# Fused agent attention with two expert layers: weight splits at other places in the program, and the negated rounding of twelve slots on GpSimd

**Profiler page.** How to read it: one execution, slowest core, us unless ns; L and a number is a source line. 1 busy time by engine, 2 the same in 40 slices (tenths; PEclk the granted TensorE clock), 3 DMA queues, 4 the chain that set the end, 5 groups by cost and what they waited for, 6 DMA issues and landing times.

```text
span 1214.1 us, 15864 instructions
## 1 busy us (share of the span) xinstructions
PE 1183.7 (97%) x4609; PEld 806.2 (66%) x4609; DVE 1068.9 (88%) x1131; ACT 1086.4 (89%) x1337; POOL 647.8 (53%) x508
## 2 busy tenths in 40 slices
PE   8877899999999999999999999999999999999998
PEld 3666666666666666666666666666666666666665
DVE  2698999999999999999999999999999999999940
ACT  4497999999999999999999999999999999999963
POOL 0022465566556556655655565565566556556565
PEclk9888999999999999999999999999999999999999
DMA  8954434334433433343343343334333433433430
GB/s 303 346 149 118 98 94 105 96 100 98 98 99 96 105 97 98 97 97 100 95 105 97 98 97 97 98 96 105 96 98 97 97 97 97 105 97 98 98 82 16
DMA packets 68803, 132.41 MB, mean 109 GB/s; under 512 B 7784, under 2 KB 64936, under 8 KB 66856
## 3 DMA queue, kind: packets, MB, share of 16 engines
q0 software_dynamic: 29952, 51.13, 23.8%
q1 hardware_dynamic: 38824, 80.95, 17.9%
HBM read 23.42 MB, written 6.39 MB: 25 GB/s over the span
## 4 chain that ended last, share of the span: by engine, by line
PE 89%; DVE 4%; ACT 3%; issue 2%; DMA 1%; POOL 0%; SPq 0%; ACTq 0%; DVEq 0%; POOLq 0%
PE acc L552 27%; PE acc L494 13%; PE hid L524 7%; PE hid L525 7%; PE hid L526 7%; PE hid L478 7%; PE hid L479 7%; PE acc L499 4%; PE acc L497 3%; PE acc L496 3%; PE acc L412 1%; DVE work L832 1%; PE hid L388 1%; ACT work L631 1%; DVE work L814 1%
## 5 line engine op out<-in xcount | busy, mean ns | idle before, releaser
L876 POOL TENSOR_TENSOR work<-work 128x960 f32<-128x960 f32 x208 | 371.5, 1786 | 183.9 <-DVE work L832 91.6
L552 PE MATMUL acc<-work,wout_sb 128*128 128x480 f32 x832 | 368.3, 565 | 0.0
L881 POOL DMA_DIRECT2D g_lo<-g_neg x208 | 182.7, 879 | 328.0 <-DMA g_lo<-work 314.3
L802 DVE TENSOR_TENSOR work<-work,hid 128x960 f32<-128x960 f32 x208 | 239.0, 1149 | 40.4 <-ACT work L631 37.3
L832 DVE SCALAR_TENSOR_TENSOR work<-work,coef 128x960 f32<-128x960 f32 x208 | 257.4, 1237 | 16.2 <-ACT work L659 16.2
L814 DVE SCALAR_TENSOR_TENSOR work<-work,coef_den 128x960 f32<-128x960 f32 x208 | 263.3, 1266 | 0.0
L807 DVE SCALAR_TENSOR_TENSOR work<-work,coef,hid 128x960 f32<-128x960 f32 x208 | 252.5, 1214 | 6.5
L656 ACT ACTIVATE work<-hid 128x960 f32<-128x960 f32 x208 | 205.2, 987 | 43.1 <-PE hid L526 42.9
L478 PE MATMUL hid<-q_att,aw_hi 113*128 113x480 f32 x416 | 224.1, 539 | 6.6 <-DVE work L807 6.6
L552 PEld LDWEIGHTS acc<-work,wout_sb 128*128 128x128 f32 x832 | 157.0, 189 | 102.4 <-issue 89.0
L631 ACT ACTIVATE work<-hid,coef 128x960 f32<-128x960 f32 x208 | 224.9, 1081 | 0.0
(11 more groups left out here) (103 smaller groups left out, 1161.8 us busy)
## 6 DMA issues: line engine op xcount, KB each, us to landing
g_lo<-work SPq DMA_DIRECT2D x208, 240.0 KB, 2.2
g_lo<-g_neg POOLq DMA_DIRECT2D x208, 240.0 KB, 3.2
outT<-y_out SPq DMA_DIRECT2D x26, 240.0 KB, 2.0
work<-v SPq DMA_DIRECT2D x6, 1024.0 KB, 6.9
work<-qT SPq DMA_DIRECT2D x12, 480.0 KB, 3.8
work<-kT SPq DMA_DIRECT2D x5, 1024.0 KB, 5.3
w_in_sb<-w_in SPq DMA_DIRECT2D x2, 1024.0 KB, 12.8
wout_sb<-w_out SPq DMA_DIRECT2D x2, 1024.0 KB, 10.2
```

The costliest lines, as they stand in the source:

```text
L552: mm = nc.tensor.matmul(acc2[:, 0:TILE], wout2_sb[:, 2 * po + c, :], rbuf[:, (j - LAG_OUT2) % R_BUFS, c, :], start=(po == 0 and c == 0), s ...
L802: nc.vector.tensor_tensor(u, u, h, ALU.mult).then_inc(v_ready, 1)
L876: nc.gpsimd.tensor_tensor(r, r, r, ALU.mult).then_inc(sq_ready, 1)
```

**Old kernel.**

| | before |
|---|---|
| time, median of 3 (lowest, highest) | 1215.57 us (1214.53, 1215.62) |
| profiled execution: time, span | 1216.22 us, 1214.1 us |
| busy share TensorE, VectorE, ScalarE, GpSimd | 97%, 88%, 89%, 53% |
| TensorE busy in 60:80, 80:100, 100:110, 110:130 | 12.77, 19.64, 5.30, 17.87 us |
| granted clock of TensorE in 100:110; in 140 to 300 | 0.74; 1.00 |
| GpSimd square L876, 128x960, mean | 1786 ns |
| VectorE L802 and L807 (one operand in PSUM), mean | 1149, 1214 ns |
| VectorE L814 and L832 (operands in SBUF alone), mean | 1266, 1237 ns |
| first w_out: DMA issued; first w_in2: issued, us to landing | 43.60; 45.02, 11.2 |
| start of VectorE's L802 of slots 0, 1, 2, 3, 4, 5, 6, 7, 8 | 58.57, 62.02, 67.26, 74.42, 79.28, 84.16, 88.90, 96.04, 105.71 |

**Reference program.**

```python
def sm(a, b):
    s = scale * (a @ b.transpose(0, 2, 1))
    e = np.exp(s - s.max(-1, keepdims=True))
    return e / (e.sum(-1, keepdims=True) + 1e-09)
x = sm(q, agents) @ (sm(agents, k) @ v)          # 12480 tokens, 49 agents, width 128
# first expert layer, d_ff 2048
h = x @ w_in
P = a[0] + a[1] * h + a[2] * h**2 + a[3] * h**3
Q = 1.0 + np.abs(b[0]) * np.abs(h) + np.abs(b[1]) * h**2
x = (P / (Q + 1e-06)) @ w_out
# second expert layer, d_ff 2048
r = np.maximum(x @ w_in2, 0.0)
out = (s * (r * r) + b2) @ w_out2
```

**Patch.** The split of the first w_out (rounding and its negative on ScalarE, remainder on GpSimd) moves from slot 2 to before ScalarE's copies of `aw_hi` and before GpSimd's slot 0. ScalarE's rounding of w_in2 moves from slot 6 to slot 0; its remainder on GpSimd moves from slot 7 to slots 1 and 2, in two halves, each after a wait on `u_ready`. `g_neg` of pairs 0 to 11 is made by GpSimd and no longer by ScalarE.

```diff
--- before.py
+++ after.py
@@ -83,7 +83,7 @@
 Q_BUFS = 4
 R_BUFS = 4
 G_BUFS = 4
-W1_SPLIT_SLOT = 2
+W2_SPLIT_SLOT = 1
 WORK = (U_BUFS + Y_BUFS + Q_BUFS + R_BUFS) * 2 * TILE
 V_END = V_RING * VC * D
 ST_END = V_END + ST_BUFS * KHALF
@@ -216,7 +216,7 @@
         h1_ready, y_ready, u_ready = sem("h1_ready"), sem("y_ready"), sem("u_ready")
         v_ready, w_ready, den1_ready = sem("v_ready"), sem("w_ready"), sem("den1_ready")
         ln_ready, inv_ready, g_ready, out1_done = sem("ln_ready"), sem("inv_ready"), sem("g_ready"), sem("out1_done")
-        gneg_ready, lo_begun = [sem("gneg_by_vector"), sem("gneg_by_scalar")], sem("lo_begun")
+        gneg_ready, lo_begun = [sem("gneg_by_vector"), sem("gneg_by_scalar"), sem("gneg_by_pool")], sem("lo_begun")
         g_copied = [sem(f"g_copied{i}") for i in range(G_BUFS)]
         glo_ready = [sem(f"glo_ready{i}") for i in range(G_BUFS)]
         wout1_hi_ready, wout1_neg_hi_ready, wout1_neg_lo_ready = sem("wout1_hi_ready"), sem("wout1_neg_hi_ready"), sem("wout1_neg_lo_ready")
@@ -265,14 +265,14 @@
 
             n = first - lag
             if n < NEG_ALONE:
-                return gneg_ready[1], n + 1
+                return gneg_ready[2], n + 1
             done = tile(lag, 0) * (PAIRS // 2) + (j - lag) % PAIRS // 2 + 1
             if (j - lag) % 2 == 0:
                 return gneg_ready[0], done - NEG_ALONE // 2
-            return gneg_ready[1], done + NEG_ALONE // 2
-
-        def neg_by_scalar(first, j):
-            return first - LAG_NEG < NEG_ALONE or (j - LAG_NEG) % 2 == 1
+            return gneg_ready[1], done - NEG_ALONE // 2
+
+        def neg_engine(first, j):
+            return 2 if first - LAG_NEG < NEG_ALONE else (j - LAG_NEG) % 2
 
         def runs(first, lag):
 
@@ -513,7 +513,7 @@
                         mm.then_inc(colsum_ready, 1)
                 if first == LAG_HID2:
                     pe.wait_ge(win2_hi_ready, 1)
-                    pe.wait_ge(win2_lo_ready, 1)
+                    pe.wait_ge(win2_lo_ready, 2)
                     pe.wait_ge(qs_copied, Q_STEPS)
                 pm, par = (j - LAG_HID2) % PAIRS, (j - LAG_HID2) % BODY // PAIRS
                 x_hi, x_lo = x1_hi[:, par, :], x1_lo[:, par, :]
@@ -609,6 +609,10 @@
             act.wait_ge(consts_ready, 5)
             act.wait_ge(v_used, VCHUNKS + 1)
             nc.scalar.activation(av_sb[LO_ROW:STACK, :], acc1[LO_ROW:STACK, 0:D], ACT.Copy).then_inc(av_odd, 1)
+            act.wait_ge(wout1_landed, 16)
+            nc.scalar.activation(wout1_hi[:], wout1_odd, ACT.Copy).then_inc(wout1_hi_ready, 1)
+            act.wait_ge(wout1_hi_ready, 1)
+            nc.scalar.activation(wout1_neg_hi[:], wout1_hi[:].bitcast(F32), ACT.Copy, scale=-1.0).then_inc(wout1_neg_hi_ready, 1)
             for c in range(4):
                 act.wait_ge(aw_ready, c + 1)
                 nc.scalar.activation(aw_hi[:, c * BANK:(c + 1) * BANK], aw_banks[c], ACT.Copy).then_inc(aw_hi_ready, 1)
@@ -639,7 +643,7 @@
                     nc.scalar.activation(x1_hi[:, par, :], acc1[:, 0:TILE], ACT.Copy).then_inc(x1_hi_ready, 1)
                 if p == Q_TURN_SLOT and next_tile:
                     q_take(tile(0, 2), 1 - parity)
-                if runs(first, LAG_NEG) and neg_by_scalar(first, j):
+                if runs(first, LAG_NEG) and neg_engine(first, j) == 1:
                     act.wait_ge(g_ready, at(1 - LAG_NEG))
                     if first >= LAG_NEG + G_BUFS:
                         act.wait_ge(out1_done, at(1 - LAG_NEG - G_BUFS))
@@ -661,12 +665,7 @@
                     q_exp(tile(0, 2), tile(0, 1))
                 if first < Q_STEPS:
                     q_copy(first)
-                if first == W1_SPLIT_SLOT:
-                    act.wait_ge(wout1_landed, 16)
-                    nc.scalar.activation(wout1_hi[:], wout1_odd, ACT.Copy).then_inc(wout1_hi_ready, 1)
-                    act.wait_ge(wout1_hi_ready, 1)
-                    nc.scalar.activation(wout1_neg_hi[:], wout1_hi[:].bitcast(F32), ACT.Copy, scale=-1.0).then_inc(wout1_neg_hi_ready, 1)
-                if first == 6:
+                if first == 0:
                     act.wait_ge(win2_landed, 16)
                     nc.scalar.activation(win2_hi[:], w_in2_sb[:], ACT.Copy).then_inc(win2_hi_ready, 1)
                 if runs(first, LAG_OUT2) and last_of_tile(j, LAG_OUT2):
@@ -787,7 +786,7 @@
                 p = j % PAIRS
                 next_tile = first // PAIRS + 1 < TILES
 
-                if runs(first, LAG_NEG) and not neg_by_scalar(first, j):
+                if runs(first, LAG_NEG) and neg_engine(first, j) == 0:
                     gb = (j - LAG_NEG) % G_BUFS
                     dve.wait_ge(g_ready, at(1 - LAG_NEG))
                     if first >= LAG_NEG + G_BUFS:
@@ -861,6 +860,8 @@
 
             q_divide(1)
             q_rest(1)
+            pool.wait_ge(wout1_hi_ready, 1)
+            nc.gpsimd.tensor_tensor(wout1_neg_lo[:], wout1_hi[:].bitcast(F32), wout1_odd, ALU.subtract).then_inc(wout1_neg_lo_ready, 1)
 
             def slot(at, at2, tile, first, j):
                 p = j % PAIRS
@@ -869,11 +870,24 @@
                     r = rbuf[:, (j - LAG_SQ) % R_BUFS]
                     pool.wait_ge(relu_ready, at(1 - LAG_SQ))
                     if first <= SLOTS:
-                        if neg_by_scalar(first, j):
+                        if neg_engine(first, j) == 1:
                             pool.wait_ge(g_ready, at(-1))
                         else:
                             pool.wait_ge(*neg_made(tile, first, j, LAG_NEG))
                     nc.gpsimd.tensor_tensor(r, r, r, ALU.mult).then_inc(sq_ready, 1)
+                if W2_SPLIT_SLOT <= first < W2_SPLIT_SLOT + 2:
+                    half = slice((first - W2_SPLIT_SLOT) * FF // 2, (first - W2_SPLIT_SLOT + 1) * FF // 2)
+                    pool.wait_ge(win2_hi_ready, 1)
+                    pool.wait_ge(u_ready, at(1))
+                    nc.gpsimd.tensor_tensor(win2_lo[:, half], w_in2_sb[:, half], win2_hi[:, half].bitcast(F32),
+                                            ALU.subtract).then_inc(win2_lo_ready, 1)
+                if runs(first, LAG_NEG) and neg_engine(first, j) == 2:
+                    gb = (j - LAG_NEG) % G_BUFS
+                    pool.wait_ge(g_ready, at(1 - LAG_NEG))
+                    if first >= LAG_NEG + G_BUFS:
+                        pool.wait_ge(out1_done, at(1 - LAG_NEG - G_BUFS))
+                    nc.gpsimd.tensor_scalar(g_neg[:, gb, :], ubuf[:, (j - LAG_NEG) % U_BUFS, 1, :], -1.0, None,
+                                            ALU.mult).then_inc(gneg_ready[2], 1)
                 if runs(first, LAG_NEG):
                     gb = (j - LAG_NEG) % G_BUFS
                     pool.wait_ge(g_copied[gb], ring_count(tile, j, LAG_NEG))
@@ -884,12 +898,6 @@
                     q_divide(tile(0, 2))
                 if p == Q_SUM_SLOT + 1 and next_tile:
                     q_rest(tile(0, 2))
-                if first == W1_SPLIT_SLOT:
-                    pool.wait_ge(wout1_hi_ready, 1)
-                    nc.gpsimd.tensor_tensor(wout1_neg_lo[:], wout1_hi[:].bitcast(F32), wout1_odd, ALU.subtract).then_inc(wout1_neg_lo_ready, 1)
-                if first == 7:
-                    pool.wait_ge(win2_hi_ready, 1)
-                    nc.gpsimd.tensor_tensor(win2_lo[:], w_in2_sb[:], win2_hi[:].bitcast(F32), ALU.subtract).then_inc(win2_lo_ready, 1)
                 if runs(first, LAG_OUT1) and last_of_tile(j, LAG_OUT1):
                     par = (j - LAG_OUT1) % BODY // PAIRS
                     pool.wait_ge(x1_ready, tile(LAG_OUT1, 1))
```

**Outcome.** New time over old: 0.998, so close to no change.

| | before | after |
|---|---|---|
| time, median of 20 (lowest, highest) | 1215.74 us (1211.93, 1220.66) | 1213.97 us (1211.14, 1216.75) |
| ratio to before, 95% interval | | 0.998 (0.9971 to 0.999) |
| span of the profiled execution | 1214.1 us | 1213.8 us |
| GpSimd busy in 60:140 | 24.98 us | 40.07 us |

The kernel is about 2 us faster, where 9.5 was forecast. The gaps of the earlier trace rows did go, and something else took most of the time back. First the timeline of the kernel after, for VectorE, ScalarE and GpSimd (start, duration, engine, line, operation, idle before and releaser); L801, L813, L831 are the L802, L814, L832 of before.

What follows compares the result with a forecast made beforehand. TensorE was taken to set the pace from slot 13, VectorE (about 4.75 us a slot) before it. Gain 12.0 us (10.0 stops, 2 ScalarE relief) less 2.5 loss, net 9.5: 1206.0 us, between 1202.5 and 1210.0.

Steps and rivals of the forecast that it cites:

- 8.2 for the splits (10.0 less 0.6 and 1.2): VectorE's three stops go, 10.0 us; less 0.6 for w_in2's rounding in slot 0 and 1.2 for a held-up all-SBUF operation.
- 1.3 for the rounding (2.0 less 0.7): Negated rounding off ScalarE gains some 2 us over slots 8 to 13, less 0.7 for a later g_neg.
- TensorE's pace before slot 13: Slots 0 to 12: TensorE starves only when VectorE stops, so time saved there reaches the end nearly whole; 10.0 us.
- the remainder of w_in2: GpSimd's 4.85 us operation stretches VectorE's all-SBUF operation to 6.29 us where its mean is 1.24; 5.05 us to regain.
- the split of w_out: Done on ScalarE, it leaves VectorE idle for 2.51 us, which moving it would remove.
- the rounding of w_in2 in slot 6: Done on ScalarE, it leaves VectorE idle for 2.47 us, which moving it would remove.
- The prologue: Before slot 0: w_out splits end at 53.3 us, first copy of aw_hi 1.0 us late, which the next copies take up.
- The rounding of w_in2 in slot 0: On ScalarE in slot 0 it takes 1.90 us and costs 0.6 after ScalarE's slack.
- The halves of the w_in2 remainder in slots 1 and 2: GpSimd's halves, 2.43 us each, run beside VectorE's PSUM operations; in slot 2 up to 2.4 lost, counted at 1.2.
- The relief of ScalarE, 2 us in slots 8 to 13: Negated rounding leaving ScalarE frees about 0.5 us a slot, worth some 2 us where ScalarE has no gap.
- A later g_neg delays g_lo, in the slack of TensorE; I add 0.7.: GpSimd's later g_neg delays g_lo within TensorE's slack; a loss of 0.7 us was added.
- The strongest way to slower: Twelve GpSimd roundings, about 0.9 us each, and both halves hold up VectorE's all-SBUF operations: 10.8 + 4.9 us, 1221 us; slower 0.04.

**Why the prediction was wrong.**

The main cause of the measured outcome: the moved splits gained 6.3 us, and the negated rounding on GpSimd gave 4.8 of them back. With ScalarE making g_neg again and all splits moved the kernel took 1209.16 us; the whole change took 1213.97. What costs is not GpSimd's work by itself but that g_neg comes from it: with GpSimd doing the same twelve operations to a place that nobody reads, and ScalarE making g_neg, the kernel took 1207.44 us. The trace shows how: two DMAs hang on the rounding in one program order. Rounding 1.48 us, copying DMA 2.2, about 0.6 until GpSimd goes on, issue of the adding DMA 0.9, then the next rounding: 5.19 us a turn, against 4.57 for a VectorE slot without query work and 4.84 for the mean of slots 8 to 12. TensorE's waits for g_lo between 60 and 140 us were 9.9 us in the whole change and 1.9 with the splits alone. That it is the order in one program, and not the slower rounding alone (1.48 us for ScalarE's 0.60), is read from this chain; no run gave the copying DMA an earlier start.

The forecast of a gain of 9.5 us was made of 8.2 for the splits (10.0 less 0.6 and 1.2) and 1.3 for the rounding (2.0 less 0.7). Measured were 6.3 for the first, and a loss of 4.8 for the second.

Point by point:

- **TensorE's pace before slot 13.** The prediction took the time saved on VectorE to reach the end nearly whole. For the remainder of w_in2 that was right: 5.05 us forecast, 5.0 found from slot 7 to 8 with the splits alone. For the split of w_out nearly: of the 2.51 us gap 0.48 stayed with the splits alone, and 0.45 was paid before it, net 1.6 by slot 3. For the rounding of w_in2 in slot 6 it was wrong: 2.47 forecast, 0.4 found, because TensorE at about 4.7 us of work a slot reaches the turning of the query weights late, and ScalarE waits 1.56 us for it. A term 2 us too large, in a step that failed in this one place.
- **The prologue.** The prediction made the first copy of aw_hi 1.0 us late by the two splits before it, and had the next copies take that up. w_out landed in time for the split to start at 50.89 us. The first copy was 0.74 us later than before, of which 0.46 was there before the split; slot 0 began 0.42 later, so the split cost it nothing. The rounding of w_in2 in slot 0 cost 0.46 us by slot 1 (0.6 forecast). Right in mechanism.
- **The halves of the w_in2 remainder in slots 1 and 2.** The second half took 3.32 us on GpSimd and not 2.37; VectorE's operation L831 (all operands in SBUF) had begun 0.12 us before it and kept its 1.21. So the 1.2 us set aside for VectorE was not lost there, and the delay fell on the first g_neg, which stands behind the half on GpSimd.
- **The relief of ScalarE, 2 us in slots 8 to 13.** It was put down to ScalarE having no gap there, which the trace of before doesn't bear out throughout: ScalarE was idle for 0.77 us before 115.93. The relief exists all the same, and is rather smaller: with GpSimd rounding only pairs 3 to 8 the kernel took 1207.20 us, 2.0 less than with all on ScalarE (intervals that overlap), and from slot 8 to 12 the changed kernel gained 1.4 us on the one before, where the splits alone gained nothing.
- **"A later g_neg delays g_lo, in the slack of TensorE; I add 0.7."** This is the step that failed. It took the rounding for a delay paid once. In GpSimd's program it is a term of a loop longer than a slot, so the delay grows: from 0.09 us after the start of VectorE's slot for pair 5 to 1.9 for pair 9. The slack carried the six turns of pairs 3 to 8 without a loss; what it did not carry were the ends. They cost about 4.1 us (pairs 0 to 2, behind the half of w_in2) and 2.7 us (pairs 9 to 11, where two query operations and x_lo, the remainder of the first layer's output, join on GpSimd). Whether twelve turns would have cost anything without that other work at the ends was not tested. The term was 0.7, the measure is 4.8, plus the 2 us of relief that it swallowed.
- **The strongest way to slower** was put as contention with VectorE, twelve roundings and both halves holding up its all-SBUF operations, for 1221 us. Contention does occur, but with the drift and not by itself: VectorE's operation L813 (L814 of before), with all its operands in SBUF, averaged 1294 ns for 1266 before, 5.8 us over 208, in slots 2 to 4 and 12 to 14. The loop pushes GpSimd's other operations and its rounding under L813 (1.87 and 2.28 us early, 3.03, 2.22 and 2.53 late, for 1.21). With the twelve roundings made for nobody, which do not drift, L813 stays at 1.21 but for one of 1.56. In the slots where the lead falls, by 2.9 and by 3.6 us, L813 is 1.7 and 4.15 us longer in all, and TensorE waits up to 3.35 and 2.90 us for g_lo at the same time. So the loop may cost as much through VectorE as through TensorE; how the 4.8 us divide was not separated.

The Trainium skill, "SBUF — State Buffer", section "SBUF: two separate sides", says that GpSimd and a VectorE operation with two SBUF inputs exclude each other for the whole instruction, whoever starts first. For GpSimd's two-input operations the traces agree on the exclusion: in the kernel before, 4.85 us of GpSimd made a 1.24 us operation last 6.29. On who goes first they are divided. At 67 us of the kernel after, VectorE began 0.12 us first, kept its 1.21 us, and GpSimd's operation took 3.32 us for 2.37. But the record of the 6.29 us starts at 99.49 and GpSimd's at 99.90, and there VectorE was the one that waited. For the negated rounding, with one input, the exclusion doesn't hold throughout. The timeline of the kernel after:

```profile
92.16 1.71 POOL L889 TENSOR_SCALAR g_neg<-work 128x480 fp32r<-128x480 f32 x1
...
93.05 1.21 DVE L813 SCALAR_TENSOR_TENSOR work<-work,coef_den 128x960 f32<-128x960 f32 x1
```

Here the two overlap and L813 takes its usual 1.21; the one at 75.56 ran beside an L813 of 1.87.

**What to carry to other kernels.**

Before an operation moves to an engine that also issues DMAs, add up its program order as a loop: the operation, the DMA that waits for it, the wait for landing, the next issue. If that turn is longer than the slot, the delay grows from slot to slot, and slack decides after how many it shows; here giving the engine only the DMAs, with the operation on another engine, took 4.8 us off. Then look at what else queues on it at the first and the last slot of the stretch, as it was there that the time went, and measure the parts of a combined change alone: here one half hid the other.

**What the runs showed of the hardware that was not expected.**

- GpSimd's negated rounding of 128x480 took 1.40 to 1.49 us (records up to 1.75 begin some 0.25 us before the end of the DMA issue ahead of them), nearly as long as its 128x960 square (1.79) and over three times VectorE's 0.41 for the same operation. The Trainium skill, "GPSIMD Engine Reference", section "Engine selection", calls one-input operations on GpSimd roughly line-rate; the measurement decides.
- Between a DMA's landing and the issue that GpSimd makes on it lay about 0.6 us each time (in the kernel after 93.89 + 2.21 = 96.10, issue at 96.69), as long as ScalarE's whole rounding.
- A lead can still be lost long after, by how two engines happen to meet: at slot 36 of the changed kernel VectorE's own g_neg fell under two GpSimd operations and took 2.37 us for 0.41. The lead over the kernel before went from 1.75 us to nothing and came back to 0.87 only. The timeline of the kernel after:

```profile
251.20 2.37 DVE L794 TENSOR_SCALAR g_neg<-work 128x480 fp32r<-128x480 f32 x1
251.32 0.82 POOL L853 TENSOR_TENSOR q_wgt<-q_wgt,q_rsum 120x196 f32<-120x196 f32 x1
251.79 1.50 POOL L905 TENSOR_TENSOR x_lo<-x,x_hi 128x480 fp32r<-128x480 f32 x1
```
